# Transposing the hidden tiles of a second MLP in 32 by 32 squares on VectorE, with transfers between partition groups

**Profile.** The page is one execution under the profiler, slowest core; times in us unless marked ns, Lnnn a source line. Parts: engine busy times, 40 slices in busy tenths (PEclk is TensorE's granted clock), DMA queues, the critical chain, the costliest instruction groups (busy, mean ns, idle before and its releaser), DMA issues.

```text
span 874.0 us, 15873 instructions
## 1 busy us (share of the span) xinstructions
PE 844.0 (97%) x4928; PEld 766.6 (88%) x4928; DVE 536.7 (61%) x1224; ACT 384.4 (44%) x886; POOL 258.1 (30%) x272
## 2 busy tenths in 40 slices
PE   3999999999989999999999999999999999999997
PEld 2888878888889999999989999999997888888885
DVE  5788889898888654334334333433457766666663
ACT  3888888888831111112111111111126655555553
POOL 5678787777675300000000000000643110111100
PEclk9899999999999999999999999999999999999999
DMA  7666556556434310000000000000230000000000
GB/s 155 151 144 148 140 150 143 142 142 151 108 99 143 86 36 1 1 1 1 1 3 1 1 1 1 1 1 1 90 104 1 24 25 24 24 16 20 24 25 36
DMA packets 45255, 51.62 MB, mean 59 GB/s; under 512 B 22112, under 2 KB 30432, under 8 KB 45216
## 3 DMA queue, kind: packets, MB, share of 16 engines
q1 hardware_dynamic: 45216, 51.08, 22.1%
HBM read 46.28 MB, written 4.79 MB: 58 GB/s over the span
## 4 chain that ended last, share of the span: by engine, by line
PE 89%; ACT 4%; DVE 3%; issue 2%; POOL 0%; DMA 0%; ACTq 0%; DVEq 0%; POOLq 0%
PE bank L1051 23%; PE bank L1067 15%; PE bank L1103 11%; PE bank L1071 8%; PE bank L1127 8%; PE bank L997 7%; PE bank L964 5%; PE bank L1130 4%; PE bank L947 3%; PE bank L951 3%; PE bank L1115 2%; ACT sc L529 1%; ACT pth L538 1%; PE bank L975 1%; DVE ptl L735 1%
## 5 line engine op out<-in xcount | busy, mean ns | idle before, releaser
L605 ACT ACTIVATE slope_h<-bank 128x384 f32<-128x384 f32 x96 | 47.3, 492 | 329.5 <-PE bank L1051 329.5
L835 DVE TENSOR_TENSOR g<-bank,slope_h 128x384 f32<-128x384 f32 x96 | 53.5, 558 | 205.8 <-ACT slope_h L605 205.8
L1051 PE MATMUL bank<-xl,winh 128*128 128x384 f32 x384 | 128.6, 335 | 1.4 <-issue 1.4
L1051 PE MATMUL bank<-xh,winh 128*128 128x384 f32 x384 | 128.8, 335 | 0.7 <-issue 0.7
L1051 PE MATMUL bank<-xh,winl 128*128 128x384 f32 x384 | 128.5, 335 | 0.0
L1067 PE MATMUL bank<-gh,wouth 128*128 128x384 f32 x384 | 128.4, 334 | 0.0
L1067 PE MATMUL bank<-gh,woutl 128*128 128x384 f32 x384 | 128.3, 334 | 0.0
L529 ACT ACTIVATE sc<-sc,negmax 128x128 f32<-128x128 f32 (+4 forms) x160 | 95.7, 598 | 28.7 <-DVE negmax L729 28.5
L471 POOL TENSOR_SCALAR w2inh<-win_raw 128x512 fp32r<-128x512 f32 x8 | 5.5, 684 | 324.2 <-PE bank L1051 321.8
L729 DVE CUSTOM_DVE_ANT_0 sc<-bank,dec 128x128 f32<-128x128 f32 (+4 forms) x160 | 85.6, 536 | 17.4 <-PE bank L964 8.9
L735 DVE TENSOR_TENSOR ptl<-bank,pth 128x128 fp32r<-128x128 f32 (+4 forms) x160 | 76.5, 478 | 10.2 <-ACT pth L538 9.3
(11 more groups left out here) (104 smaller groups left out, 1790.4 us busy)
## 6 DMA issues: line engine op xcount, KB each, us to landing
qk_raw<-in_qkT SPq DMA_DIRECT2D x64, 288.0 KB, 4.2
dec<-cum_scratch SPq DMA_DIRECT2D x31, 288.0 KB, 3.3
win_raw<-in_w_in SPq DMA_DIRECT2D x24, 256.0 KB, 3.0
wout_raw<-in_w_out SPq DMA_DIRECT2D x18, 256.0 KB, 2.7
out_x<-o_t SPq DMA_DIRECT2D x18, 256.0 KB, 2.0
v_raw<-in_v SPq DMA_DIRECT2D x32, 128.0 KB, 3.0
w2out_raw<-in_w_out SPq DMA_DIRECT2D x4, 256.0 KB, 2.7
v_raw<-in_v SPq DMA_DIRECT2D x32, 16.0 KB, 2.6
```

What stands on the lines that cost most here:

```text
L1051: last = mm(o, w[:, n, k, :], x[:, k, :], start=(m == 0), stop=(m == len(passes) - 1))
```

**Old kernel.**

| what | value |
|---|---|
| time, median of 3 runs | 876.64 us (874.1 to 877.09) |
| the profiled execution: its span | 874.0 us |
| TensorE busy, weight loads | 844.0 us (97%), 766.6 us (88%) |
| VectorE, ScalarE, GpSimd busy | 536.7 us (61%), 384.4 us (44%), 258.1 us (30%) |
| TensorE on the chain that ended last | 89% of the span |
| granted TensorE clock, last 35 of 40 slices | 0.9 or more of full speed |
| second MLP, 715 to 874 us: `turn2`'s transposes (L1115) | 13.5 us for 104 |
| the same: ScalarE's copy yth (L653) | 1028 ns each |
| stores of the output, 256 KB each | 2.0 us from issue to landing (median) |

**Reference program.**

```python
def _moe2_ref(x, w_in, w_out, g_ln):          # x: 2304 x 512, w_in: 512 x 1024, w_out: 1024 x 512
    h = x @ w_in
    h_max = np.max(h, axis=-1, keepdims=True)
    e = np.exp(h - h_max)
    sm = e / (np.sum(e, axis=-1, keepdims=True) + 1e-09)
    solu = h * sm
    mu = np.mean(solu, axis=-1, keepdims=True)
    var = np.mean((solu - mu) ** 2, axis=-1, keepdims=True)
    ln = (solu - mu) / np.sqrt(var + 1e-06) * g_ln
    return (ln @ w_out).astype(np.float32)
```

**Change tried.** For tiles 1 to 16 `turn2` is left out. VectorE transposes y inside each 32 by 32 square right after `front` (`turn_blocks`, into yq), and the sync engine moves the squares to their partitions with 16 transfers of 32 partitions by 1 KB from SBUF to SBUF (`gather`, into yT). `turned_hi` and `turned_lo` read yT in SBUF rather than PSUM, with the columns regrouped. Tiles 0 and 17 keep TensorE's transposes. The store of tile t-2 is issued behind the gather of tile t.

```diff
+        yq = [place(f"yq{p}", [P, QUADS, NF2, 32], F32, c) for p in range(2)]
+        yT = [place(f"yT{p}", [P, QUADS, NF2, 32], F32, c) for p in range(2)]
...
+        def on_pe(t):
+            return isinstance(t, int) and t in (0, TILES - 1)
+        def moves(t, p):
+            return 8 * QUADS * QUADS * (t + p)
+        def turned_tile(t, p):
+            if on_pe(t):
+                return bank[:, 4:6, :].rearrange("p h (b a c) -> p (h b) a c", a=QUADS, c=32)
+            return yT[p][:].rearrange("p a j c -> p j a c")
+        def by_token(t):
+            return t[:].rearrange("p j (a c) -> p j a c", a=QUADS)
...
-            with sp.Fori(0, TILES // 2) as u:
-                for p in range(2):
-                    store(2 * u + p, p)
+            def gather(t, p):
+                sp.wait_ge(y_blocks, t)
+                if not early(t, 3):
+                    sp.wait_ge(yt_lo, t - 1)
+                for a in range(QUADS):
+                    for q in range(QUADS):
+                        sp.dma_start(yT[p][32 * q:32 * q + 32, a, :, :], yq[p][32 * a:32 * a + 32, q, :, :]
+                                     ).then_inc(y_moved[p], 16)
+            for t in range(1, TILES - 1):
+                gather(t, t % 2)
+                if t >= 2:
+                    store(t - 2, t % 2)
+            for t in range(TILES - 3, TILES):
+                store(t, t % 2)
...
             def turned_hi(t, p):
-                act.wait_ge(y_turned, t + 1)
+                if on_pe(t):
+                    act.wait_ge(y_turned, 1 if t == 0 else 2)
+                else:
+                    act.wait_ge(y_moved[p], moves(t, p))
...
-                nc.scalar.activation(yth[p][:], bank[:, 4:6, :].rearrange("p a (b c) -> p (a b) c", c=P), ACT.Copy
+                nc.scalar.activation(by_token(yth[p]), turned_tile(t, p), ACT.Copy
                                      ).then_inc(yt_hi, 1)
...
+            def turn_blocks(t, p):
+                dve.wait_ge(y_done, t + 1)
+                if early(t, 2):
+                    dve.wait_ge(g_used, NF * CHUNKS)
+                elif not early(t, 3):
+                    dve.wait_ge(y_moved[p], moves(t - 2, p))
+                nc.vector.transpose(yq[p][:].rearrange("p q j c -> p j q c"), y_t[p][:]).then_inc(y_blocks, 1)
...
             def turned_lo(t, p):
                 dve.wait_ge(yt_hi, t + 1)
-                nc.vector.tensor_tensor(ytl[p][:], bank[:, 4:6, :].rearrange("p a (b c) -> p (a b) c", c=P),
-                                        f32(yth[p][:]), ALU.subtract).then_inc(yt_lo, 1)
+                nc.vector.tensor_tensor(by_token(ytl[p]), turned_tile(t, p),
+                                        f32(by_token(yth[p])), ALU.subtract).then_inc(yt_lo, 1)
...
                     front(t + 1, 1 - p)
+                    if not late_tile(t, 2):
+                        turn_blocks(t + 1, 1 - p)
...
-                turn2(t, p)
+                if on_pe(t):
+                    turn2(t, p)
```

More of the change, by code:

```diff
@@ L53, in mlp_attention_kernel @@
     STEPS = 2 * QB
+    QUADS = P // 32
     AHEAD = 4
@@ L236, in mlp_attention_kernel @@
         rs_done = sem("rs_done")
+        y_blocks = sem("y_blocks")
+        y_moved = [sem(f"y_moved{p}") for p in range(2)]
         y_turned = sem("y_turned")
@@ L889, in front @@
                 nc.vector.tensor_scalar(stt[:, 6:7], stt[:, 5:6], VAR_EPS, None, ALU.add).then_inc(st_step, 1)
-                if not early(t, 2):
-                    dve.wait_ge(y_turned, t - 1)
                 nc.vector.scalar_tensor_tensor(out=y_t[p][:], in0=solu[p][:], scalar=stt[:, 4:5], in1=g_row[:],
                                                op0=ALU.subtract, op1=ALU.mult).then_inc(y_done, 1)
+            def turn_blocks(t, p):
[5 more added lines that the diff above has]
+                nc.vector.transpose(yq[p][:].rearrange("p q j c -> p j q c"), y_t[p][:]).then_inc(y_blocks, 1)
             def turned_lo(t, p):
                 dve.wait_ge(yt_hi, t + 1)
-                nc.vector.tensor_tensor(ytl[p][:], bank[:, 4:6, :].rearrange("p a (b c) -> p (a b) c", c=P),
-                                        f32(yth[p][:]), ALU.subtract).then_inc(yt_lo, 1)
+                nc.vector.tensor_tensor(by_token(ytl[p]), turned_tile(t, p),
+                                        f32(by_token(yth[p])), ALU.subtract).then_inc(yt_lo, 1)
             def newton(t, p):
@@ L1111, in turn2 @@
                     pe.wait_ge(x2_act, 2 * CHUNKS + 2)
-                else:
-                    pe.wait_ge(yt_lo, t)
                 for j in range(NF2):
```

**After the run.** Slower: a run takes 1.9% more time than it did.

The changed kernel takes 892.82 us (median; 891.52 to 895.47) against 876.16 us before (now four runs): the ratio is 1.019, with a 95% interval of 1.0164 to 1.0216, so it is 16.7 us slower. Its profiled execution has a span of 892.2 us, against 874.0 us; the 18.2 us between these two are what the traces can explain.

A forecast was written before the change was run, and what follows sets the result against it. The prediction took a two-tile loop through sixteen serial issues as the bound: its terms sum to 24.0 us, 12.0 a tile against 11.77, losing about 4 us over 16 tiles. It forecast 882 us, range 865 to 895.

The forecast's parts named there:

- TensorE's 0.87 us per tile: Eight removed TensorE transposes: 0.87 of 11.77 us a tile, at most 13.9 us over 16 tiles.
- a loop over two tiles: Squares, 16 issues, landing, ScalarE's copy, next tile's root, VectorE's small steps and first part: 12.0 us a tile against 11.77.
- an ordinary pass: VectorE's transpose of the squares, 1024 elements per partition: taken as 1.23 to 1.28 us, like its other full passes.
- 0.76 us of slack: VectorE was said to have only this much slack per tile, with the squares' transpose coming on top.
- together 24.0 us for two tiles: Sum of the two-tile loop: issues 8.4, landing 2.0, copy 1.03, root 3.03, small steps 0.60, first part 7.28, squares 1.25, handovers 0.4.
- 0.56 was read off two unlike neighbouring issues: Sync engine's issue spacing, taken as 0.56 us even at 16 KB, so 15 steps are 8.4 us.
- The landing: Last transfer's arrival after its issue: about 2.0 us, as for the output's stores, possibly longer between partitions.
- 16 tiles lose about 4 us: Loss over the 16 changed tiles at 12.0 us a tile against 11.77 before.
- The other side of the forecast: Issues every 0.35 us or so: loop about 20.8 us, TensorE sets the pace, about 13 us saved, 864 us.

The follow-up runs named there:

- 4 transfers and plain squares: Changed kernel with 4 transfers a tile instead of 16, squares of neighbouring columns, second product's weight rows reordered to match: 869.97 us, 0.9922 of before.

**Why the prediction was right in its direction and too small in its size.**

The main cause of the 16.7 us: a tile's 512 KB were moved by 16 transfers that the sync engine issues one after another, 9.4 us to the start of the last issue and 1.84 us from there to its landing, and ScalarE waits for the last of them: 11.3 us from the first issue to the last landing. With 4 transfers of the same bytes per tile, the kernel took 869.97 us instead of 892.82, faster than the 876.6 of before; with each of those cut into four again it took 911.94, more than the change because these narrower transfers are dearer each (0.72 us from issue to issue instead of 0.63, and 2.51 us to land).

Right was the step that TensorE's 0.87 us per tile could not be won, since a loop over two tiles becomes longer than TensorE's work: squares, 16 issues, landing, ScalarE's copy, the root for the next tile, VectorE's first part. Taking the root out of that loop, with the transfers untouched, brought the kernel from 892.8 to 883.7 us and the pace from 12.43 to 11.60 us a tile. That took a second move, x's high part behind the softmax, which keeps GpSimd's instruction off VectorE's small step: with the root alone moved up the kernel stayed at 894.0 us; there the copy waited for the root, and the small step took 1.25 us instead of 0.22.

Right was also that VectorE's transpose is an ordinary pass: 1.25 us, as forecast. Wrong was that VectorE had only 0.76 us of slack for it, the wait for TensorE: it also waited 1.80 us for ScalarE's root, and the pass went in there. Added alone to the kernel before, it left the time at 876.88 us.

Off was the size, in two steps. First, the sum of the loop, "together 24.0 us for two tiles": the trace shows 25.08 us for the even tiles and 24.63 for the odd ones. The issues stand 0.63 us apart where 0.56 was read off two unlike neighbouring issues, so 15 steps are 9.4 us and not 8.4. The landing was shorter (1.84 for 2.0), and a gap of 0.45 us at VectorE, in the even tiles' loop, was not in the sum. So the pace is 12.43 us a tile over the stage, not 12.0, against 11.79 before: 9.6 us where "16 tiles lose about 4 us" had been worked out. The loss is a small difference of two nearly equal paces, so 0.9 us too little in a loop of 24 more than halved it.

Second, and larger, the sum knew the pace only; the first and the last tile stood in it at nothing. The longer way of a tile must also be gone through once before the first moved tile comes out: the copy of tile 1 starts at 686.23 us instead of 679.26, 7.0 us late, because its squares were ready at 674.8 and their sixteen transfers took until 686.2. With four transfers it started at 679.47 to 680.23. At the other end, the last moved tile has no product to hide its transfers behind: TensorE idled 7.71 us, which the pace already holds, and then ran at a granted clock of 0.50 for its first eight products, which cost the 1.7 us by which the end is longer. The three parts, 6.97, 9.56 and 1.67 us, make the 18.2 us between the two profiled executions; the forecast of 882 us, some 6 us more than before, had only the middle one, at less than half its size in the sum. That the measured time still lies inside the forecast range of 865 to 895 us owes to its width and not to the sum.

The other side of the forecast, some 864 us if an issue took only 0.35 us, did not come: an issue cost 0.63 us. Fewer issues came near it: with 4 transfers a tile 869.97 us, where VectorE set the pace.

**What to carry to other kernels.**

Count transfers, not bytes: on one queue each issue has its price, and a chain that waits for the last of n pays n of them before the landing. A transfer of 32 partitions by 4 KB onto 128 partitions cost as much to issue as one of a quarter of its size (it landed later, 2.7 us instead of 1.9), so choose the placement that one transfer can fill. When a step is moved to another path, add up the path's latency once for the first item and once for the last, besides the pace; and look whose program order stands behind the wait, for reordering one engine took half the loss back here (9.1 of 16.7 us).

**What the runs showed of the hardware.**

- Between 32 and 128 KB an issue's length did not depend on the bytes: sixteen transfers of 32 KB took 10.0 us to issue, four of 128 KB took 2.5 us; the landing took 1.9 and 2.7 us (medians). Narrower ones were worse: 32 KB from 8 source partitions took 0.72 us each, landing after 2.51 us instead of 1.84.
- VectorE's transpose of 32 by 32 squares took 1.25 us for 128x1024 float32 with neighbouring columns and 2.02 us with every fourth column.
- VectorE's small step on 128x1 values, with both inputs in SBUF, took 1.25 us instead of 0.22 when it fell on GpSimd's low part of x, and ended with it; GpSimd's instruction took 1.6 to 2.4 us there instead of 1.29. The Trainium skill, "SBUF — State Buffer", section "Who interferes with whom", says that a VectorE instruction with two SBUF inputs contends with a GpSimd instruction that reads SBUF, and that the order of issue decides who waits. By that rule, the trace agrees for the small step, and for VectorE's low part where it began 0.83 us behind GpSimd's instruction (1.55 us). With 4 transfers and plain squares the order does not show in the start times: the low part began 0.04 us behind GpSimd's instruction, took its usual 1.18 us, and GpSimd's took 2.38. The change opened the low part to this, for it reads yT from SBUF where it had read PSUM; in the changed kernel itself the two did not meet (small step 0.22 us, GpSimd's instruction 1.29 us).
